# Attention by two pairs instead of one, inside a fused attention and two-layer MLP kernel

### Which function is being tuned?

```python
# attention: 4 batches, 8 heads, 576 positions, 64 dims, window of 64
scores = scale * q @ k.T;  mask = (rel >= 0) & (rel < 64)
attn = softmax(where(mask, scores, -1e9))       # sum + 1e-9
x = (attn @ v) as 2304 x 512
h = x @ w_in;   x = maximum(0.01 * h, h) @ w_out        # 512 -> 2048 -> 512
h = x @ w_in2;  out = (h * cos(h)) @ w_out2
```

### What was edited?

From the third chunk on the eight pairs go as four units of two. A unit's two blocks of scores are done together, at step 22u, and its two blocks of values together, at step 22u + 34. Scores of both pairs fill `st_ps` side by side, and so do values; one copy takes both values out. The second pair gets a second `probsT`, in the place of the third staging buffer of the mixed weights, so that ring has two buffers. The eighth pair is also moved by VectorE and GpSimd. The steps at which the mixed weights are made are spread differently.

```diff
@@ -70,9 +70,11 @@
 
 MIX_PAIRS = 3
 MIX_SUMS = 6
-MIX_HI = {8: (P1, P6), 14: (P2,), 19: (P7,), 24: (P5,), 26: (P4,), 31: (P3,)}
-MIX_LO = {10: (P1, P6), 16: (P2,), 21: (P7,), 26: (P5,), 28: (P4,), 33: (P3,)}
-STAGES = 3
+MIX_HI = {8: (P1,), 12: (P6,), 16: (P2,), 21: (P7,), 25: (P5,), 29: (P4,), 33: (P3,)}
+MIX_LO = {10: (P1,), 14: (P6,), 18: (P2,), 23: (P7,), 27: (P5,), 31: (P4,), 35: (P3,)}
+STAGES = 2
+UNIT = 22
+UNIT_VALUES = 34
 ON_DVE = 4
 QRING = 4
 VRING = 4
@@ -119,7 +121,7 @@
 
 def by_blocks(c, p):
 
-    return c >= 2 and p < PAIRS - 1
+    return c >= 2
 
 
 def blocks_before(c, p):
@@ -185,8 +187,8 @@
         h2 = at("h2", AT_QK + 4 * KT * BIG, [P, 2, 2, BIG])
         xt = at("xt", AT_QK + 8 * KT * BIG, [P, 3, KH, HALF])
         turns = at("turns", AT_QK + 8 * KT * BIG + 12 * KH * HALF, [P, BIG])
-        stage_places = (AT_STAGE, AT_STAGE + 8 * KH * P, AT_WRAW + 12 * DM)
-        stage = [at(f"stage{k}", place, [P, 2, KH, P], F32R) for k, place in enumerate(stage_places)]
+        stage = [at(f"stage{k}", AT_STAGE + 8 * KH * P * k, [P, 2, KH, P], F32R) for k in range(STAGES)]
+        probsT2 = [probsT, at("probsT1", AT_WRAW + 12 * DM, [P, 4 * P])]
         angles = [at("angles0", AT_ACT, [P, BIG]), at("angles1", AT_GRAW, [P, BIG])]
         y2 = [at("y2_0", AT_Y, [P, 4, DM]), at("y2_1", AT_QK + 8 * KT * BIG, [P, YB - 4, DM])]
 
@@ -342,6 +344,7 @@
 
             def load_down(t):
                 if t < WSTAGES2:
+                    sp.wait_ge(pv_done, NPAIRS)
                     sp.wait_ge(mixed_stored[(PRODUCTS * FP - 1) % STAGES], 16 * ((PRODUCTS * FP - 1) // STAGES + 1))
                     sp.wait_ge(mixed_stored[STAGES - 1], 16 * (PRODUCTS * FP // STAGES))
                 else:
@@ -488,9 +491,9 @@
 
                 g = pair(c, p)
                 pool.wait_ge(blocks_done, blocks_before(c, p) + 1)
-                pool.wait_ge(pv_done, g)
+                pool.wait_ge(pv_done, g if p == 0 else g - 1)
                 source = probs[:, (p + 2) % PRING, :].rearrange("q (t k) -> q t k", t=4)
-                target = probsT[:].rearrange("k (t q) -> k t q", t=4)
+                target = probsT2[p % 2][:].rearrange("k (t q) -> k t q", t=4)
                 for i in range(4):
                     for j in range(4):
                         last = pool.tensor_copy(target[32 * j:32 * j + 32, :, 32 * i:32 * i + 32],
@@ -529,7 +532,7 @@
             for u in range(2 * FT):
                 split_half(u)
             for c in range(2, N1):
-                for p in range(PAIRS - 1):
+                for p in range(PAIRS):
                     move_blocks(c, p)
             sum_x(0)
             for j in range(1, FT - LEAD):
@@ -545,14 +548,14 @@
 
         @block.tensor
         def _(pe):
-            def score_tiles(g, st):
+            def score_tiles(g, st, c0=0):
                 u = qk_sb[:, g % QRING, :]
                 for i in range(2):
                     for h in range(2):
                         rows = slice(D * h, D * h + D)
                         for a in range(2):
                             q0 = P * i + TILE * a
-                            mm = pe.matmul(st[TILE * a:TILE * a + TILE, h, P * i:P * i + P], u[rows, q0:q0 + TILE],
+                            mm = pe.matmul(st[TILE * a:TILE * a + TILE, h, c0 + P * i:c0 + P * i + P], u[rows, q0:q0 + TILE],
                                            u[rows, QC + q0:QC + q0 + P], start=True, stop=True)
                 mm.then_inc(scores_done, 1)
 
@@ -561,17 +564,37 @@
                     mm = pe.transpose(st[:, 1, P * b:P * b + P], probs[:, g % PRING, P * b:P * b + P], ident_sb[:])
                 mm.then_inc(transposed, 1)
 
-            def value_tiles(g, st):
+            def value_tiles(g, st, c0=PAIR, blocks=probsT):
                 v = v_sb[:, g % VRING, :]
                 for i in range(2):
                     for a in range(2):
                         for h in range(2):
                             v0 = P * (2 * i + a) + D * h
                             k0 = P * (2 * h + i) + TILE * a
-                            o0 = PAIR + P * i + TILE * a
+                            o0 = c0 + P * i + TILE * a
                             mm = pe.matmul(st[D * h:D * h + D, 0, o0:o0 + TILE], v[:, v0:v0 + D],
-                                           probsT[:, k0:k0 + TILE], start=True, stop=True)
+                                           blocks[:, k0:k0 + TILE], start=True, stop=True)
                 mm.then_inc(pv_done, 1)
+
+            def scores_of_two(c, u):
+                p = 2 * u
+                for k in (p, p + 1):
+                    pe.wait_ge(qk_in[k % QRING], 16 * (2 * c + k // QRING))
+                pe.wait_ge(scores_read, pair(c, p))
+                pe.wait_ge(o_copied, pair(c, max(p - 2, 0)) - PAIRS0)
+                if p == 0:
+                    pe.wait_ge(probsT_done, tensor_before(c, 0))
+                for k in (p, p + 1):
+                    score_tiles(k, st_ps, PAIR * (k % 2))
+
+            def values_of_two(c, u):
+                p = 2 * u
+                pe.wait_ge(scores_read, pair(c, min(p + 4, PAIRS)))
+                pe.wait_ge(o_copied, pair(c, p) - PAIRS0)
+                for k in (p, p + 1):
+                    pe.wait_ge(moved, blocks_before(c, k) + 1)
+                    pe.wait_ge(v_in[k % VRING], 16 * (2 * c + k // VRING))
+                    value_tiles(k, st_ps, PAIR * (k % 2), probsT2[k % 2])
 
             def scores(c, p):
                 g = pair(c, p)
@@ -612,6 +635,13 @@
 
             def attention(c, k):
                 p, r = k // STEP, k % STEP
+                if c >= 2:
+                    for u in range(PAIRS // 2):
+                        if k == UNIT * u:
+                            scores_of_two(c, u)
+                        if k == UNIT * u + UNIT_VALUES:
+                            values_of_two(c, u)
+                    return
                 if r == 0 and p <= PAIRS:
                     if p >= 2:
                         values(c, p - 2)
@@ -832,13 +862,19 @@
                 p, r = k // STEP, k % STEP
                 if r == 4 and 1 <= p < PAIRS and not by_blocks(c, p - 1):
                     copy_transposed(c, p - 1, st_ps)
-                if r == 4 and p < PAIRS:
+                if c < 2 and r == 4 and p < PAIRS:
                     exps(c, p)
+                if c >= 2:
+                    for u in range(PAIRS // 2):
+                        if k == UNIT * u + 4:
+                            exps(c, 2 * u)
+                        if k == UNIT * u + 9:
+                            exps(c, 2 * u + 1)
                 i, slot = mix_slot(c, p, r)
                 if p < PAIRS:
                     for e in MIX_HI.get(slot, ()):
                         mixed_hi(i, e)
-                if k == PAIRS * STEP + 4:
+                if c < 2 and k == PAIRS * STEP + 4:
                     copy_transposed(c, PAIRS - 1, st_ps)
 
             def split_x_block(kt, width):
@@ -1071,17 +1107,17 @@
                     dve.wait_ge(transposed, tensor_before(c, 0) - 1 + p)
                 dve.transpose(probs[:, (p + 2) % PRING, :], probs[:, p % PRING, :]).then_inc(blocks_done, 1)
 
-            def scale_mask(c, p, st):
+            def scale_mask(c, p, st, c0=0):
                 g = pair(c, p)
                 if p == 0:
                     dve.wait_ge(mask_in, 16 * (c + 1))
-                dve.wait_ge(scores_done, g + 1)
+                dve.wait_ge(scores_done, pair(c, p | 1) + 1 if c >= 2 else g + 1)
                 if not is_first(c):
                     place_free(c, p)
                 t = 0 if is_first(c) else 2 * (p % 2)
                 seen = bass.AP(tensor=mask_sb, offset=P * t, ap=[[WIDE, P], [0, 2], [1, PAIR]])
                 dve.scalar_tensor_tensor(out=probs[:, p % PRING, :].rearrange("p (h k) -> p h k", h=2),
-                                         in0=st[:, :, 0:PAIR], scalar=SCALE, in1=seen,
+                                         in0=st[:, :, c0:c0 + PAIR], scalar=SCALE, in1=seen,
                                          op0=ALU.mult, op1=ALU.add).then_inc(scores_read, 1)
 
             def row_max(c, p):
@@ -1111,8 +1147,43 @@
                     dve.wait_ge(x_ready, KT * c)
                 dve.tensor_copy(x_raw[:, hp, t0:t0 + PAIR], st[:, 0, PAIR:2 * PAIR]).then_inc(o_copied, 1)
 
+            def copy_two(c, u):
+                dve.wait_ge(pv_done, pair(c, 2 * u + 1) + 1)
+                if u == 0:
+                    dve.wait_ge(x_ready, KT * c)
+                dve.tensor_copy(x_raw[:, u, :], st_ps[:, 0, :]).then_inc(o_copied, 2)
+
+            def attention_of_two(c, k):
+                for u in range(PAIRS // 2):
+                    p, r = 2 * u, k - UNIT * u
+                    if r == UNIT_VALUES + 1:
+                        copy_two(c, u)
+                    if r == 1:
+                        scale_mask(c, p, st_ps)
+                        row_max(c, p)
+                    if r == 6:
```

(28 more changed lines are left out.)

### Where does the old version spend its time?

The page is one execution under the profiler, slowest core; times in us unless marked ns, Lnnn a source line. Parts: engine busy times, 40 slices in busy tenths (PEclk is TensorE's granted clock), DMA queues, the critical chain, the costliest instruction groups (busy, mean ns, idle before and its releaser), DMA issues.

```text
span 853.8 us, 13225 instructions
## 1 busy us (share of the span) xinstructions
PE 841.0 (98%) x5020; PEld 716.7 (84%) x5020; DVE 435.7 (51%) x706; ACT 408.8 (48%) x864; POOL 253.6 (30%) x425
## 2 busy tenths in 40 slices
PE   8899999999999999999999999999999999999998
PEld 5789877887778777788888898898889898898986
DVE  5674656436653466523111565465664555654544
ACT  5766543435343444423433654465643555634533
POOL 4674256404552066504343130006030015000000
PEclk9999999999999999999999999999999999999999
DMA  8762254305443064213313462332552422622401
GB/s 296 247 210 96 76 177 153 114 1 182 146 141 113 13 227 139 87 63 123 136 50 122 147 236 87 106 154 87 197 209 87 147 113 87 240 93 96 164 1 74
DMA packets 40382, 111.80 MB, mean 131 GB/s; under 512 B 3840, under 2 KB 6784, under 8 KB 37248
## 3 DMA queue, kind: packets, MB, share of 16 engines
q1 hardware_dynamic: 40320, 110.97, 37.3%
HBM read 86.84 MB, written 24.12 MB: 130 GB/s over the span
## 4 chain that ended last, share of the span: by engine, by line
PE 92%; ACT 3%; DVE 2%; issue 2%; DMA 0%; POOL 0%; ACTq 0%; DVEq 0%; SPq 0%
PE h_ps L637 23%; PE y_ps L654 22%; PE h_ps L701 20%; PE y_ps L722 15%; PE st_ps L722 7%; PE st_ps L572 2%; PE st_ps L555 2%; ACT probs L821 1%; PE st_ps L561 1%; DVE probs L1083 1%; ACT turns L953 0%; PE st_ps L755 0%; DVE angles L1220 0%; ACT angles L957 0%; ACT g_both L861 0%
## 5 line engine op out<-in xcount | busy, mean ns | idle before, releaser
L654 PE MATMUL y_ps<-g_both,w_down 128*128 128x512 f32 (+1 forms) x960 | 213.1, 370 | 0.2 <-DVE g_both L1163 0.2
L701 PE MATMUL h_ps<-xc,mixed 128*128 128x384 f32 x1008 | 204.1, 337 | 1.5 <-ACT h L929 1.3
L701 PEld LDWEIGHTS h_ps<-xc,mixed 128*128 128x128 f32 x1008 | 180.8, 188 | 17.9 <-ACT h L929 1.8
L654 PEld LDWEIGHTS y_ps<-g_both,w_down 128*128 128x128 f32 x960 | 167.2, 188 | 32.2 <-issue 2.8
L637 PE MATMUL h_ps<-x_hi,w_up 128*128 128x512 f32 (+1 forms) x640 | 185.1, 373 | 0.0
L496 POOL COPY probsT<-probs 32x128 f32<-32x128 f32 x336 | 118.5, 353 | 166.8 <-DVE probs L1072 92.1
L722 PE MATMUL y_ps<-w_down,g 128*128 128x512 f32 x576 | 155.9, 394 | 0.2 <-DVE g L1232 0.2
L1163 DVE TENSOR_TENSOR g_both<-g_raw,g_both 128x512 fp32r<-128x512 f32 (+1 forms) x80 | 57.9, 724 | 149.0 <-ACT g_both L861 149.0
L637 PEld LDWEIGHTS h_ps<-x_hi,w_up 128*128 128x128 f32 x640 | 114.2, 188 | 22.0 <-issue 2.8
L637 PE MATMUL h_ps<-x_lo,w_up 128*128 128x512 f32 (+1 forms) x320 | 117.9, 369 | 0.0
L722 PEld LDWEIGHTS y_ps<-w_down,g 128*128 128x128 f32 x576 | 106.2, 188 | 13.5 <-DVE g L1232 0.6
(11 more groups left out here) (90 smaller groups left out, 745.2 us busy)
## 6 DMA issues: line engine op xcount, KB each, us to landing
mixed<-mixed_w SPq DMA_DIRECT2D x24, 1792.0 KB, 7.4
mixed_w<-stage SPq DMA_DIRECT2D x56, 256.0 KB, 2.1
qk_sb<-qk SPq DMA_DIRECT2D x36, 288.0 KB, 3.5
v_sb<-values SPq DMA_DIRECT2D x36, 256.0 KB, 4.0
w_raw<-w_in SPq DMA_DIRECT2D x32, 256.0 KB, 3.1
w_raw<-w_out SPq DMA_DIRECT2D x32, 256.0 KB, 3.6
x<-layer_out SPq DMA_DIRECT2D x3, 1536.0 KB, 11.6
layer_out<-y_out SPq DMA_DIRECT2D x4, 1024.0 KB, 5.0
```

Of the source, the lines that this page charges most:

```text
L654: mm = pe.matmul(y_ps[m // 2][:, m % 2, 0:width], w_down[:, j, w, cols], g_both[:, r, g, 0:width], start=j == 0 and a == 0, stop=j == FT - ...
L701: mm = pe.matmul(h_ps[:, e % 2, 0:HALF], mixed[q % 2][:, e, w, kt], xc[:, e, x, kt], start=e in OPENS and kt == 0 and a == 0, stop=kt == K ...
```

### How fast was the old version?

| | |
|---|---|
| median of three runs | 856.7 us (855.63 to 857.12) |
| profiled execution | 855.63 us, its span 853.8 us |
| TensorE matmul busy | 841.0 us, 98% |
| VectorE busy | 435.7 us, 51% |
| ScalarE busy | 408.8 us, 48% |
| GpSimd busy | 253.6 us, 30% |
| GpSimd copies into probsT (L496) | 336 of 353 ns, 118.5 us |
| TensorE share of the chain that ended last | 92% |

### What was predicted before the run?

The prediction took TensorE to bound the changed chunks and summed 856.7 us before, less 2.9 us saved, plus 2 us of new waits, to about 855.6 us; likeliest 855.5 us, range 852.5 to 859 us.

### What happened to the run time?

The kernel now needs 1.1% more time.

The changed kernel took 864.91 us (median of four runs, 864.14 to 870.51) against 856.17 us for the kernel before: ratio 1.0109, 95% interval 1.0086 to 1.0133. It is slower by 8.7 us, outside the forecast range. (The kernel before had a fourth run beside it, which moves its median from 856.7 to 856.17 us.) The profiled execution took 864.14 us, with a span of 862.1 us against 853.8.

What follows compares the result with a forecast made beforehand.

Steps and rivals of the forecast that it cites:

- What bounds it: In the chunks changed, TensorE's stream sets the time; only work taken out of it or new waits move it.
- Which waits: Queries and keys of pairs 5 and 7, loaded behind values and stores in SyncE's list: waits at about four places.
- the size of the waits: TensorE's new waits for queries and keys: 0.3 to 1.5 us each, 2 us in all.
- The saving: TensorE's stream per chunk: no transposes and attention entered 8 times, not 11; 0.9 us, some 2.9 us in three chunks.
- entries: TensorE going into attention's small matmuls: some 0.2 us each beside the matmuls; 2 x 0.2 us saved per chunk.
- The transposes: At the end of a chunk, taken out of TensorE's stream: 0.5 us saved per chunk.
- The rival: Held stores, doubled pair loads, and query and key loads add 1.5 us at each of six units: 862 us; slower 0.22.

### Why was the prediction wrong?

**The main cause.** The kernel became 8.7 us slower because TensorE stood still four times, 8.6 us in all, ahead of the scores of a unit of two pairs, until the queries and keys of its second pair had landed, and ran at the lower clock after two of these waits, which cost another 4.5 us. The change itself saved 6.2 us. The changed order makes both pairs' inputs due at once, while the list of SyncE still loads the second pair's behind a load of values (held until the values of an earlier unit are done), up to three stores and two loads of weights. With only the two loads of queries and keys put side by side in that list, and everything else as changed, the kernel took 850.2 us: no wait was left, 14.7 us less than the changed kernel and 6.3 us less than the kernel before.

**What bounds it: right.** The forecast said that TensorE's stream is the time in these chunks and that only new waits could lengthen it. Between 86 and 400 us TensorE had no wait in the kernel before and these four alone in the changed one.

**Which waits: right in kind.** The forecast named the load of queries and keys of the second pair of the third and of the fourth unit, held behind values and stores in one in-order list, and the ring of two staging buffers, which makes a product wait for a held store. The waits fell just there: two at the third unit, two at the fourth. That there were four, as forecast, is in part luck, since no working stood behind the count and six places were open. The Trainium skill, "DMA: Bandwidth & Descriptors", section "Anatomy of one DMA — SWDGE (gpsimd) path", says, in its account of transfers issued by GpSimd, that a semaphore wait takes place on the issuing sequencer, ahead of dispatch, and that the DMA engines do not wait. The trace agrees for the transfers that SyncE issues here: SyncE stood up to 8.5 us at a load of values, and what lay behind that load in its list was issued after it.

**The step that failed: the size of the waits, put at 2 us and measured at 8.6 us.** The forecast priced the chain at medians of the old schedule, 2.1 us for a store and 3.3 us for queries and keys, and had the load issued 4.8 to 6 us after the turn of the values. Against scores due 8.05 us after the values, these figures give waits of 0.1 to 1.3 us, where it wrote 0.3 to 1.5 us. At the longest wait the load went out 7.9 us after the values began (117.04 to 124.98 us), mainly because the held load of values and two held stores went out back to back: the two stores landed after 4.6 us in the median, not 2.1, and ScalarE, which waited 6.7 us for one of them, made the next product only then. Two loads of weights, 0.9 us to issue, also stood ahead of the load. The load itself took 3.95 us, not 3.3. A second link shows where the ring has three buffers again, so that no product waits long for a held store: 3.4 us of waits stayed and the kernel took 854.86 us. There VectorE did the copy, normalisation and transposition of the same step ahead of the last product, 2.5 us that the forecast did not have. That this link made those waits is read from the timeline and was not tested by a run of its own.

**The term that was missing: the clock.** After the 3.72 us wait the mean granted clock was 0.66 in the ten microseconds around it, and twelve matmuls of 512 columns took 5.01 us and not 3.02; around a 2.05 us wait it was 0.83. From the scores at 128.93 us to the next values took 12.32 us, against 9.46 us for the same stretch undisturbed; from those at 151.49 us 11.00 us. Together these are 4.4 us, which adds half of what the waits cost. In part of these stretches TensorE ran at 1.2 GHz and not at 2.4 GHz. The Trainium skill, "TensorE: Matmul & The Clock Gate", section "What's actually happening", says that the clock depends on how busy the array has been, with these two levels. By that rule a wait can cost more than its length, and the trace agrees for the waits of 3.72 and 2.05 us; after one of 2.16 us the clock stayed at 1.00. This term takes the time out of the range: with the waits and the saving as measured and no loss of clock, 856.2 + 8.6 - 6.2 is 858.6 us, just inside the forecast 852.5 to 859 us. The forecast had put it at nothing.

**The saving: half of what it was.** The forecast had 0.9 us a chunk, 2.9 us in all, from transposes of 0.5 us and entries of 0.2 us into small matmuls (an entry is TensorE's going from large matmuls to small ones and back). Three times 0.9 is 2.7, and 856.7 - 2.9 + 2 is 855.8 where it wrote 855.6: slips too small to matter. Measured without waits the saving is 2.1 us a chunk, 6.2 us in all. The two errors point in opposite ways: 6.6 us too little wait, 3.3 us too little saving. The transposes were right: with the eighth pair alone taken off TensorE's transposes in the old order, a chunk took 0.5 us less and the kernel 1.5 us less. The rest was mis-sized. Without waits, eight steps with the scores of two pairs took 192.47 - 185.73 = 6.74 us, 1.30 us over the 5.44 us of the steps; one pair had cost 0.82 us. So a second block of the same kind adds 0.48 us, where the forecast took 0.6 us as pure work, and an entry is 0.34 us and not 0.2. Values followed by scores, as six times a chunk before, cost 1.45 us, and values of two pairs about 1.30 us like the scores. Before, that makes 2 x 0.82 + 6 x 1.45 + 2 x 0.83 = 12.0 us a chunk, after 8 x 1.30 = 10.4 us: the 1.6 us that are left beside the transposes.

**The rival: in part right.** The strongest way to the other side was given as 1.5 us at each of six units and 862 us. It was four waits, three of them longer than 1.5 us, with the lower clock behind two, and 864.9 us.

**Not the cause by itself.** The ring of two buffers with its spread of the products, put into the kernel before, took 855.94 us, like before. With the two loads side by side ScalarE waited 33.9 us for stores, as much as in the changed kernel, and nothing was lost: idle time of an engine off the path. The ring has a part only through SyncE's list, where it keeps the load of queries and keys behind a late store: with a third buffer and the list as changed the kernel took 854.86 us, 10 us less than with two. With the stores put ahead of the load of values it took 858.3 us. Neither took all waits away. Working by two pairs costs nothing either, as the 850.2 us show.

### What carries over to other kernels?

When work that came one by one is grouped, everything that it reads becomes due at the start of the group: move the loads of all its members ahead in the issuing engine's list, past anything that waits for results, before anything else is changed. Judge such a list by its latest wait and by landing times when several transfers leave together, not by the medians of a relaxed schedule. On TensorE, price a wait of about two microseconds or more at up to twice its length, since the clock may fall behind it: a wait of 1.79 us cost another 1.6 us here, one of 3.72 us another 2.9 us.

### What was not expected of the hardware?

The clock did not fall after every wait of like length. In the changed kernel it fell after waits of 3.72 and 2.05 us and not after 2.16 us; with a third staging buffer it fell after 1.79 us (339.81 to 350.86 us is 11.05 us where 9.46 is usual) and not after 1.63 us. In the kernel with the stores issued ahead of the load of values it fell after 2.38 and 2.74 us and not after 0.50 and 0.53 us. A fall cost 1.5 to 1.6 us in four of the five cases and 2.9 us behind the wait of 3.72 us. The wait of 2.84 us at the start, which every kernel here has, was followed by a slow stretch in three of the seven profiled executions; in the changed kernel it put all that follows 1.5 us later. What decides it was not tested. The two levels of single runs of the kernel before, 855.7 and 857.1 us, differ by about as much. In the 25 runs taken beside the experiments those up to 856.0 us have a mean granted clock of 0.999 to 1.000 and those from 856.8 us on one of 0.997 to 0.999, which fits; where in those runs the clock was low was not seen.
